# Attention scores per head on 64 array rows into two PSUM banks, and denominators kept in PSUM

### Which function is being tuned?

```python
# batch 4, heads 8, sequence 768, head_dim 40, all float32
for t in range(S):
    m_new = np.maximum(f_gate[:, :, t] + m, i_gate[:, :, t])
    f_stab = np.exp(f_gate[:, :, t] + m - m_new)
    i_stab = np.exp(i_gate[:, :, t] - m_new)
    C = f_stab * C + i_stab * outer(v_t, k_t)      # 40 x 40 state of each head
    n = f_stab * n + i_stab * k_t
    denom = np.maximum(np.abs(n . q_t), 1.0)
    y[:, :, t] = sigmoid(o_gate[:, :, t]) * (C @ q_t) / denom
x = y.transpose(0, 2, 1, 3).reshape(3072, 320)
x = moe_layer(x)      # 8 experts, 320 -> 1024 -> 320, equal capacity
x = moe2_layer(x)     # 8 experts, top-1 by softmax
```

### What was edited?

Each head's scores become a product of their own: the head's 64 partitions of keys against its 64 partitions of queries, 128 columns. The even heads of the unit go to one PSUM bank and the odd heads to another, and both banks are used by every unit, where before the two banks alternated between units. So the scores of a unit now wait for the multiply of the unit just before. The block-diagonal tile, its zero fills and its two loads per batch row go. The multiply reads the scores across the two banks by a strided view. The scratch tile of the denominators moves from SBUF to PSUM bank 0, and max(|x|, 1) is made as max(max(-x, 1), x), again in two operations. The eight banks become slices of one PSUM tensor.

```diff
-QLOADS = 5
+QLOADS = 3
...
-        qD = sb("qD", [P, B, PB, 2, P])
...
+        scores_psum = sh.banks[:, 3:5, 0:PR * P].rearrange("p j (r t) -> p j r t", t=P)
+        den = bank[0][:, 0:HU]
...
-                for j in range(2):
-                    half = bass.ds(c * (B * P) + (b * P + PW * j), PW)
-                    sp.dma_start(qD[PW * j:PW * j + PW, b, :, j, :],
-                                 a["qT"][half, :].rearrange("p (r t) -> p r t", t=P)).then_inc(in_qk[b], 16)
...
-            for j in range(2):
-                nc.gpsimd.memset(qD[PW * (1 - j):PW * (2 - j), :, :, j, :], 0.0).then_inc(zeroed, 1)
-                pool.wait_ge(zeroed, j + 1)
...
-                nc.vector.tensor_tensor(Pm[:, par, :, :].rearrange("p h t -> p (h t)"), p_S[par][:, :],
-                                        W[:, k % QB, :, :].rearrange("p h t -> p (h t)"), ALU.mult).then_inc(P_done, 1)
+                nc.vector.tensor_tensor(Pm[:, par, :, :].rearrange("p (r j) t -> p j r t", j=2), scores_psum,
+                                        W[:, k % QB, :, :].rearrange("p (r j) t -> p j r t", j=2), ALU.mult).then_inc(P_done, 1)
...
-                nc.vector.scalar_tensor_tensor(den[:, :], num[:, k % QB, :, D], -1.0, num[:, k % QB, :, D], ALU.mult, ALU.max).then_inc(den_done, 1)
+                nc.vector.tensor_scalar(den, num[:, k % QB, :, D], -1.0, 1.0, ALU.mult, ALU.max).then_inc(den_done, 1)
                 wait_done(dve, den_done, 2 * u)
-                nc.vector.tensor_scalar(den[:, :], den[:, :], 1.0, None, ALU.max).then_inc(den_done, 1)
+                nc.vector.tensor_tensor(den, den, num[:, k % QB, :, D], ALU.max).then_inc(den_done, 1)
                 wait_done(dve, den_done, 2 * u + 1)
-                nc.vector.reciprocal(rden[:, k % QB, :], den[:, :]).then_inc(rd_done, 1)
+                nc.vector.reciprocal(rden[:, k % QB, :], den).then_inc(rd_done, 1)
...
-            pe.wait_ge(zeroed, 2)
...
-                wait_done(pe, P_done, u - 2)
+                wait_done(pe, P_done, u - 1)
                 for r in range(PR):
                     pair = k % 2 * PR + r
-                    mm = nc.tensor.matmul(p_S[par][:, 2 * r * P:(2 * r + 2) * P], kT[:, b, pair, :],
-                                          qD[:, b, pair, :, :].rearrange("p j t -> p (j t)"), start=True, stop=True)
+                    for j in range(2):
+                        half = slice(PW * j, PW * j + PW)
+                        mm = nc.tensor.matmul(p_S[j][:, r * P:(r + 1) * P], kT[half, b, pair, :], qT[half, b, pair, :],
+                                              start=True, stop=True)
                 mm.then_inc(S_psum, 1)
...
-    sh.bank = [ctx.enter_context(nc.psum_tensor(f"bank{i}", [P, 512], FP)) for i in range(8)]
+    sh.banks = ctx.enter_context(nc.psum_tensor("banks", [P, 8, 512], FP))
+    sh.bank = [sh.banks[:, i, :] for i in range(8)]
```

More of the change, by code:

```diff
@@ L105, in attention @@
         inter, num = sb("inter", [P, HU, V1]), sb("num", [P, QB, HU, V1])
-        den, rden, scaled = sb("den", [P, HU]), sb("rden", [P, QB, HU]), sb("scaled", [P, 2, HU, D])
+        rden, scaled = sb("rden", [P, QB, HU]), sb("scaled", [P, 2, HU, D])
         xs = sb("xs", [P, B, DM])
@@ L116, in attention @@
         in_o = [sem(f"in_o{c}") for c in range(NC)]
-        gate_o, zeroed = sem("gate_o"), sem("zeroed")
+        gate_o = sem("gate_o")
         G_psum, S_psum, O_psum, xT_psum, L_psum = pe_sems = [
```

### What does the profiler show before the change?

One profiled execution on the slowest core, in us unless ns is written; L12 is line 12 of the kernel. 1 busy time (PEld: TensorE's weight loads), 2 busy tenths in 40 slices (PEclk: granted clock), 3 DMA queues, 4 the chain that ended last, 5 costly groups with the idle time before them and its releaser, 6 DMA issues. The chain is left out here.

```text
span 756.6 us, 16703 instructions
## 1 busy us (share of the span) xinstructions
PE 691.5 (91%) x5161; PEld 647.0 (86%) x5161; DVE 494.3 (65%) x1485; ACT 293.1 (39%) x764; POOL 405.4 (54%) x550
## 2 busy tenths in 40 slices
PE   0899999999547999999999999789999999999996
PEld 0799999999426898998999999549999999999996
DVE  5799999999566676867775543736463655546651
ACT  4322223222004554555535546206252544526430
POOL 8787878887107836575766766513241135142351
PEclk9999999999656999999999999789999999999998
DMA  8977667762564333444344543726534066071510
GB/s 275 236 187 198 187 182 186 194 180 66 161 184 143 114 95 118 131 151 134 95 128 120 168 135 110 232 67 231 173 96 146 14 213 215 20 224 50 179 38 21
DMA packets 99643, 109.60 MB, mean 145 GB/s; under 512 B 39053, under 2 KB 83726, under 8 KB 99568
## 3 DMA queue, kind: packets, MB, share of 16 engines
q1 hardware_dynamic: 88384, 84.27, 38.8%
q0 software_dynamic: 4080, 12.61, 5.1%
q10 hardware_dynamic: 7104, 11.80, 4.7%
HBM read 89.45 MB, written 20.02 MB: 145 GB/s over the span
## 5 line engine op out<-in xcount | busy, mean ns | idle before, releaser
L560 POOL TENSOR_TENSOR parts_w2l<-all_w,parts_w2h 128x320 fp32r<-128x320 f32 x128 | 111.5, 894 | 136.9 <-ACT parts_w2h L547 136.5
L620 DVE SCALAR_TENSOR_TENSOR l_hl<-bank,l_hh 128x384 fp32r<-128x384 f32 (+1 forms) x168 | 82.8, 494 | 108.5 <-ACT l_hh L616 107.8
L616 ACT ACTIVATE l_hh<-bank 128x384 fp32r<-128x384 f32 (+1 forms) x168 | 73.7, 439 | 166.3 <-PE bank L601 166.3
L597 PE MATMUL bank<-l_xh,parts_w1h 128*128 128x384 f32 x256 | 91.6, 358 | 3.4 <-DVE l_xh L590 1.6
L598 PE MATMUL bank<-l_xl,parts_w1h 128*128 128x384 f32 x256 | 87.1, 340 | 0.0
L599 PE MATMUL bank<-l_xh,parts_w1l 128*128 128x384 f32 x256 | 86.8, 339 | 0.0
L607 PE MATMUL bank<-parts_w2h,l_hh 128*128 128x320 f32 x232 | 74.6, 321 | 0.0
L608 PE MATMUL bank<-parts_w2l,l_hh 128*128 128x320 f32 x232 | 71.7, 309 | 0.0
L609 PE MATMUL bank<-parts_w2h,l_hl 128*128 128x320 f32 x232 | 71.6, 309 | 0.0
L1490 PE MATMUL bank<-parts_w2h,l_hh 128*128 128x320 f32 x192 | 65.8, 343 | 0.0
L554 POOL TENSOR_TENSOR parts_w1l<-all_w,parts_w1h 128x384 fp32r<-128x384 f32 x64 | 62.1, 1005 | 0.2
(11 more groups left out here) (255 smaller groups left out, 1811.3 us busy)
## 6 DMA issues: line engine op xcount, KB each, us to landing
all_w<-in_moe_w SPq DMA_DIRECT2D x16, 1024.0 KB, 5.4
all_w<-in_moe_w SPq DMA_DIRECT2D x10, 1280.0 KB, 6.4
all_w<-in_moe_w SPq DMA_DIRECT2D x32, 256.0 KB, 6.5
all_w<-in_moe_w ACTq DMA_DIRECT2D x6, 1280.0 KB, 7.7
att_kT<-in_kT SPq DMA_DIRECT2D x24, 256.0 KB, 2.8
att_qD<-in_qT SPq DMA_DIRECT2D x48, 128.0 KB, 3.1
att_qT<-in_qT SPq DMA_DIRECT2D x24, 256.0 KB, 3.1
rows<-tok_pad SPq DMA_DIRECT2D x8, 483.0 KB, 7.3
```

The costliest lines, as they stand in the source:

```text
L560: ops.tensor_tensor(sh.w2l[:, r, p, :], sh.w2[:, p, :], sh.w2h[:, r, p, :].bitcast(FP), ALU.subtract).then_inc(sh.w2_low, 1)
L597: T.matmul(dst, sh.w1h[:, r, k, f], xh[:, k, :], start=k == 0, stop=False)
L616: return nc.scalar.activation(hh, src, ACT.Relu)
L620: return nc.vector.scalar_tensor_tensor(hl, src, 0.0, hh.bitcast(FP), ALU.max, ALU.subtract)
```

### What were the times without the change?

| what | value |
|---|---|
| median of 3 runs | 758.09 us |
| the profiled execution's own time | 758.32 us |
| its span | 756.6 us |
| mean granted TensorE clock | 0.959 |
| TensorE busy | 691.5 us (91%) |
| weight loads busy | 647.0 us (86%) |
| VectorE busy | 494.3 us (65%) |
| GpSimd busy | 405.4 us (54%) |
| ScalarE busy | 293.1 us (39%) |

### What did the forecast say?

TensorE was taken to set attention's pace, with VectorE 7% behind; scores gaining 0.24 us in each of 48 units give 11.5 us, so 758.1 - 11.5 is about 747 us, range 739 to 757 us.

### Faster or slower?

The edit cost 15.7% of the run time.

The kernel became slower: 876.54 us (875.71 to 885.66, 5 runs) against 757.86 us before (5 runs), a ratio of 1.157 with a 95% interval of 1.152 to 1.163. The prediction was 747 us, with a range up to 757 us.

What follows compares the result with a forecast made beforehand.

Steps and rivals of the forecast that it cites:

- strongest way to a slower kernel: Attention scores on TensorE: no overlap, every weight load exposed, 1.3 us, 0.4 us more a unit, 777 us; slower by over 2%: 0.04.
- Scores side by side: Attention scores on TensorE: eight 128-column products alternating between array halves take 0.68 us a unit instead of 0.92.
- five slots of 0.115 us: Attention scores on TensorE: the eight products' time if the halves overlap and each head's two passes stay in order, 0.58 us.
- The forecast of 11.5 us: Whole attention stage: gain from shorter scores on TensorE, 0.24 us a unit over 48 units.
- The wait for the multiply: Scores banks in attention: held until the multiply ends at 121.33, next scores at 121.87, so 0.5 us of slack.
- Denominators in PSUM: VectorE in attention: two operations from 361 and 269 ns to near 200 ns, about 0.2 us less a unit.

### Why was the prediction wrong?

**The main cause of the outcome.** With the scores' products on 64 of the 128 array rows, TensorE stays at its lower clock, 1.2 GHz, for all of attention. Before the change it ran at the higher one, 2.4 GHz, from 29.2 us of the span on, about 6 us after that stage's first products. Since TensorE is busy without a break there, its pace is the kernel's: a unit takes 5.98 us where it took 3.46, and 48 x 2.52 = 121 us is about the loss of 118.7 us. The number that shows the cause: with everything of the change kept but the scores' products put back on all 128 rows (same count of instructions, same columns, same two banks, same wait, denominators in PSUM), the kernel took 760.89 us against 876.54. The block-diagonal queries, their loads and zero fills came back with it, which are more work and not less. The number that shows the clock: the eight products of the weighted scores (Pm) with V, untouched by the change, take 1.73 us instead of 0.81. With a dense stretch put ahead of attention the same kernel took 878.14 us, at the same durations and with a granted clock of 0.50 on record, which is 1.2 GHz. And the changed kernel's own trace has its first rise of the clock at 359.2 us, behind attention.

**The step that failed.** The prediction summed each change of instructions at the durations of the trace before: the scores were to go from 0.92 to 0.68 us a unit, a gain of 11.5 us. It took for granted that all other instructions on TensorE keep their durations. They don't: of the 2.52 us that a unit lost, the scores are 0.24 us (1.16 against 0.92) and the other products 2.28. The sign of it was in the profile before, where the scores at 26.46 us take 1.8 us and those at 30.98 us 0.92, both with 1.00 in the clock column. The stage begins at the low clock, and after the change it no longer left it. The prediction's strongest way to a slower kernel (777 us) priced only the scores themselves, without any overlap and with 0.05 us for each weight load, a figure that no row shows. The overlap came and the loss lay elsewhere, so it had the wrong mechanism, and its 19 us were far too mild.

**Scores side by side: right in kind, near in size.** The prediction took 0.68 us for the scores of a unit, between five slots of 0.115 us (0.58 us) with the two halves of the array side by side and 0.81 us without. At the high clock they take 0.64 to 0.65 us (after the dense stretch, and again beside two added products on all rows). The slots are others, though: after the dense stretch the eight instructions start in four pairs, the two of a pair 0.01 us apart, at 29.55, 29.76, 29.87 and 29.98 us, and the next group starts at 30.19. Four slots of 0.11 us and some 0.2 us of pauses make up the 0.64, so the nearness of the size is in part luck. The Trainium skill, page TensorEngine Tiling (Array Packing), section Tiling Modes, says that different tiles can load weights and multiply in parallel, and that a change of the tiling mode drains TensorE. The trace agrees with both: the eight take less than the 0.95 us of their full-row twins, and in the changed kernel an idle time of 0.20 us and of 0.23 us stands before the weight loads of the scores and of the Pm products, where the kernel with full rows has none.

**What the change would be worth at the high clock.** Beside two added products the changed kernel showed two units in 244.67 - 237.07 = 7.60 us, of which the added products take 0.52 us a unit. This leaves 3.28 us, against 3.46: an estimate of 48 x 0.18 = 9 us of gain, which no run reached. The forecast of 11.5 us was about the right size for a clock that the kernel didn't get. The Pm products after the scores take 0.91 us there where 0.81 stood, which gives some of it back.

**The wait for the multiply: right.** The scores of a unit now wait for the multiply of the unit before, and the prediction saw 0.5 us of slack there. The wait costs TensorE 1.1 us in the whole stage of the changed kernel, nearly all before the second unit's scores, and 0.4 us in the kernel that keeps it with full rows.

**Denominators in PSUM: right, without effect.** The two operations on the denominators were put at about 200 ns and took 167 and 170 ns on average, where 361 and 269 stood. The operations changed along with the place of their tile, so what the place alone gives isn't shown. With full rows VectorE's busy time in 40 us fell from 37.16 to 33.66 us and the kernel is no faster (ratio 1.004, 1.000 to 1.008), as TensorE sets the pace.

**What stays open.** What in the 64-row products keeps the clock low, and how added work brings the high one. One added product of 512 columns on all rows in each unit brought it for parts of a few stretches (885.21 us), two brought it for about 31 and 54 us and lost it in between (852.15 us), and two on 64 rows not at all (907.91 us), one run each. In the first two of these the clock also fell while TensorE was busy without a break. The kernel before has 64-row products too, two of the six instructions of the logits, and holds the high clock. Whether it is the idle half of the array, the two halves running side by side, or the pauses before the weight loads was not separated. The run that put the two upper heads first was meant for the second of these; its scores overlapped as before (1.17 us against 1.16; 879.49 us in all). The Trainium skill, page TensorE: Matmul & The Clock Gate, section Part 1: The HAM clock gate, says that the throttled state is the default and that activity releases it. The trace before agrees (half rate at first, full rate later), and the changed kernel adds that a TensorE that is busy for 40.00 of 40 us can stay throttled.

### What carries over to other kernels?

A change of TensorE's products is priced in two sums: the changed instructions at the rows' durations, and then all instructions of the stage at either clock, since a change like this one can lose the higher one for the whole stage; here the second sum was ten times the first. Read the clock from the duration of an instruction that the change doesn't touch (0.81 or 1.73 us for the same eight), not from a busy share or from the clock column alone. Packing products on half of the rows would have given some 9 us here by the estimate above and cost 118.7 us, so it is to be tried with the whole stage and not with the products alone.

### What did the runs show of the hardware that was not expected?

- TensorE at 100% busy (40.00 of 40 us) ran at 1.2 GHz for all of attention, some 290 us. A dense stretch ahead of it gave the high clock for a few us only: the scores at 29.55 us took 0.64 us, those at 34.48 us 1.16 us.
- The clock can fall without a pause: with two added products on all rows in each unit it went from 1.00 (48 to 56 us) to 0.50 after 57 us, with TensorE busy all the time.
- The clock column said 1.00 in the changed kernel where the durations were those of a recorded 0.50. The trace of the changed kernel has no clock event before 359.2 us. In the kernel with the dense start, where a change of clock stands on record, the column and the durations agree.
- The 64-row products overlap in either order of the heads, and a 64-row product of another kind (512 columns of bf16) also had scores starting 0.01 us after it.
- Operations of VectorE on four elements that took 361 and 269 ns in SBUF on average took 167 and 170 ns with the scratch tile in PSUM and the two operations recast.
